# Attention with memory, a rational MLP and a soft mixture of experts on one core: TensorE's steps and final stretch reordered, unused products placed in its waits, and another layout of the expert weights

### What does this kernel compute?

```python
# attention: B, H, S, D = 4, 8, 768, 64; chunks of 32 rows, 16 rows of left and 8 of right context, 8 memory slots
for c in range(S // 32):
    k_full = concatenate([mem_k, k[:, :, l_start:r_end]], axis=2)      # v_full alike
    a = softmax(scale * q_c @ k_full.T)
    out[:, :, c_start:c_end] = a @ v_full
x = out.transpose(0, 2, 1, 3).reshape(3072, 512)
# MLP with a rational activation: w_in 512 x 2048, w_out 2048 x 512
h = x @ w_in
P = a[0] + a[1] * h + a[2] * h**2 + a[3] * h**3
Q = 1.0 + abs(b[0]) * abs(h) + abs(b[1]) * h**2
x = (P / (Q + 1e-6)) @ w_out
# soft mixture of experts: 8 experts, 4 slots each, phi 512 x 32, w1 8 x 512 x 1024, w2 8 x 1024 x 512
logits = x @ phi
d = softmax(logits, axis=0)              # over the 3072 tokens
slot_input = d.T @ x                     # 32 x 512
slot_out[e] = relu(slot_input[e] @ w1[e]) @ w2[e]
c = softmax(logits, axis=1)              # over the 32 slots
result = c @ slot_out
```

### What does the change do?

1. **TensorE's step.** `scores` moves from behind `hidden(n, 0)` to the end of the step and one tile ahead (`scores(n+2)`, after `slots`). For steps 3 to 23 `logits(n-2)` of the step's beginning becomes `logits(n-1)` between `slots(n-2)` and `scores(n+2)`; step 2 holds both. `d_transpose` transposes all 128 rows of `dT`, not 32. ScalarE's `part_copy` moves to the step's beginning.
2. **The drain.** `add_quadrants(23)` is put ahead of `slots(22)`, `logits(23)` ahead of `d_transpose(22)`; VectorE leaves `accumulate(21)` out of step 23 and does it in step 24 behind `running_max(22)`; the second `running_max` comes earlier; ScalarE computes `dT` before `scl` for the last tile; `scl` and `tsum` have two columns.
3. **Unused products.** `spin(count, bank, x)` multiplies a 128 x 128 block by another, float32, into a bank that nothing reads. At the start: 10 before `scores(0, 0)`, 7 after it, 3 after the transposes of p, 5 after `attend`, 3 after `scores(0, 1)`; in the drain 1, 4, 3, 1 and 1; then 3, 3, 3 and 1 in front of the waits for `acc_done`, `accT_sb`, `si_sb` and `siT_sb`.
4. **Buffers and loads.** q, k and v have one buffer each; q and k of tile n are loaded when `scores(n-1)` is done, v of tile n when `attend(n-1)` is done. `xn` is put on `sc`, `rs` on `mx`. The room made is for 7 pieces in `early`; 3 pieces then lie in the room of q, k and v, 16 in `w_hi` and `w_lo`, and the ring has 39 places. At the start `w_in`'s last piece comes before v of tile 1.

```diff
-        qT = sb("qT", [P, 2, HP * P])
-        kw = sb("kw", [P, 2, HP, C, SLOTK])
-        v_in = sb("v_in", [P, 2, C, HP, D + 1])
+        qT = sb("qT", [P, HP * P])
+        kw = sb("kw", [P, HP, C, SLOTK])
+        v_in = sb("v_in", [P, C, HP, D + 1])
...
-        early = sb("early", [P, 2048])
+        early = sb("early", [P, 7168])
...
+            def load_qk(n):
+                need(sp, sc_psum, n)
+                sp.dma_start(qT[:, :], qT_d[n // T, n % T]).then_inc(q_ready, 16)
+                sp.dma_start(kw[:, :, :, :], kw_d[n // T, n % T]).then_inc(k_ready, 16)
+
+            def load_v(n):
+                need(sp, o_psum, n)
+                sp.dma_start(v_in[:, :, :, :], vw_d[n // T, n % T]).then_inc(v_ready, 16)
...
+            for i in range(EARLY, 60):
+                k = i - EARLY
+                if k == 0:
                     sp.wait_ge(sc_psum, N)
+                elif k == 1:
+                    sp.wait_ge(o_psum, N)
+                elif k == 2:
+                    sp.wait_ge(xT_psum, N)
+                elif k < ATT + WF:
+                    if (k - ATT) % 4 == 0:
+                        sp.wait_ge(h_psum, (N - 1) * FC + (k - ATT) // 4 + 1)
...
+            def spin(count, bank, x):
+
+                for _ in range(count):
+                    mm(bank[:, 0:P], x[:, 0:P], x[:, P:2 * P], start=True, stop=True)
...
-                transpose(l_bank(n)[:, 2 * P + NS:2 * P + 2 * NS], dT[0:NS, :]).then_inc(dk_psum, 1)
+                transpose(l_bank(n)[:, 2 * P + NS:3 * P + NS], dT[:, :]).then_inc(dk_psum, 1)
...
-                if nxt:
-                    scores(*nxt)
                 if second:
                     wp_product(2)
-                if prev2 and not last:
-                    if known and n == 2:
-                        pe.wait_ge(wp_sb, 1)
+                if n == 2:
+                    pe.wait_ge(wp_sb, 1)
                     logits(*prev2)
...
-                if prev2:
+                if prev2 and not last:
                     add_quadrants(*prev2)
+                if drain:
+                    pe.wait_ge(h_read, FC * N)
+                    spin_drain(b, t, 1)
...
                 if drain:
+                    spin_drain(b, t, 4)
                     g_transposes(*prev, 3)
+                    spin_drain(b, t, 3)
+                    logits(*prev)
                 if prev2:
                     d_transpose(*prev2)
-                if drain:
-                    logits(*prev)
+                    spin_drain(b, t, 1)
...
+                if drain:
+                    add_quadrants(*prev)
                 if prev2:
                     slots(*prev2)
-
+                if prev and 2 <= n < N:
+                    logits(*prev)
+                if nxt2:
+                    scores(*nxt2)
+
+            pe.wait_ge(consts_done, 2)
+            spin(10, sl, acc)
             pe.wait_ge(const_ready, 16)
             scores(0, 0)
+            spin(7, sl, acc)
             p_transposes(0, 0)
+            spin(3, sl, acc)
             attend(0, 0)
+            spin(5, sl, acc)
             x_transposes(0, 0)
+            scores(0, 1)
+            spin(3, sl, acc)
...
-                if prev2:
+                if prev2 and n <= N:
                     running_max(*prev2)
+                if n == N:
+                    accumulate(*tile(-3))
...
+                if n == N:
+                    running_max(*prev)
...
-                if prev2:
+                if prev2 and n != N - 1:
                     accumulate(*prev2)
```

More of the change, by code:

```diff
@@ L73, in build @@
         cst = sb("cst", [P, cst_d.shape[1]])
-        bm = sb("bm", [P, 2])
-        cq = sb("cq", [P, 1])
         mx = sb("mx", [P, 2, HP])
[L77 to L82, removed]
+        rs = mx
+        few = sb("few", [P, 11])
+        bm, nm, scl, tsum = (few[:, 2 * i:2 * i + 2] for i in range(4))
+        cq, ntm, dsum = (few[:, 8 + i:9 + i] for i in range(3))
+        xn = sc
         w_raw = [x.rearrange("p (k n) -> p k n", n=512)
@@ L106, in build, with place @@
         QUARTER = DM * FE // 4 // P
[L107 to L113, removed]
-        for f in range(FC):
[L115 to L120, removed]
+        QB = 4 * QUARTER
+        in_hi, in_lo, in_att, in_tmp, in_early, in_g, in_wout = ((offset[x] + 31) // 32 * 32 for x in (
+            "w_hi", "w_lo", "qT", "hs", "early", "g", "wout"))
+        EARLY, ATT, WF, LATE, LEFT_G, TMP = 7, 3, 16, 2, 2, 5
+        assert offset["x_hi"] >= in_att + ATT * QB and offset["hs"] >= in_att + (ATT + LATE) * QB
+        assert offset["early"] >= in_tmp + TMP * QB and offset["wout"] >= in_early + EARLY * QB
+        spots = [in_early + QB * i for i in range(EARLY)]
+        spots += [in_att + QB * i for i in range(ATT)]
+        for f in range(FC):
+            spots += [x + QB * (2 * f + i) for i in range(2) for x in (in_hi, in_lo)]
+        spots += [in_att + QB * (ATT + i) for i in range(LATE)]
+        spots += [in_g + QB * i for i in range(LEFT_G)]
+        spots += [in_tmp + QB * i for i in range(TMP)]
+        spots += [in_wout + QB * i for i in range(4)]
+        RING = len(spots)
+        ring = [nc.alloc_sbuf_tensor_at(f"place{i}", [P, QUARTER], f32, offset=o) for i, o in enumerate(spots)]
+        def place(stage, c):
+            return ring[(4 * stage + c) % RING]
         HC = DM // 2
@@ L208, in build @@
         cT_dve = sem("cT_dve")
-        stage_ready = [sem(f"stage_ready{i}") for i in range(SLOTS)]
+        stage_ready = [sem(f"stage_ready{i}") for i in range(16)]
         last_ready = sem("last_ready")
@@ L274, in load_woT @@
                 sp.dma_start(woT[:, kd, :, :], w_outT[kd]).then_inc(woT_ready[kd], 16)
-            load_qk(0, 0)
+            load_qk(0)
             load_w_in(0)
-            load_v(0, 0)
+            load_v(0)
             load_w_in(1)
-            load_qk(0, 1)
+            load_qk(1)
             load_w_in(2)
-            load_v(0, 1)
             load_w_in(3)
+            load_v(1)
             for kd in range(KD):
                 load_woT(kd)
[L286 to L293, removed]
-                    sp.wait_ge(wp_psum, 1)
-                if t > 3:
-                    for f in (2 * t - 8, 2 * t - 7):
-                        sp.dma_start(wout[:, 4 * f:4 * f + 4, :], w_out[:, 4 * f:4 * f + 4, :]).then_inc(wout_ready, 16)
@@ L323, in _ @@
-            sp.wait_ge(stage_used, 15 - SLOTS + 1)
+            for n in range(2, N):
+                load_qk(n)
+                load_v(n)
+                if n < 6:
+                    for i in range(2 * (n - 2), min(2 * n - 2, EARLY)):
+                        load_quarter(i // 4, i % 4)
+                if n == 4:
+                    sp.wait_ge(wp_psum, 1)
+                if 4 <= n < 8:
+                    f = n - 4
+                    sp.dma_start(wout[:, 4 * f:4 * f + 4, :], w_out[:, 4 * f:4 * f + 4, :]).then_inc(wout_ready, 16)
@@ L549, in _ @@
             step(B, 1)
+            spin_drain(B, 2, 3)
             pe.wait_ge(acc_done, N)
@@ L575, in expert_hidden @@
                         i = mm(h_banks[grp][NS * c:NS * c + NS, half, :], siT[:, kd, :],
-                               place[stage][c][:, 512 * half:512 * half + 512], start=kd == 0, stop=kd == KD - 1)
+                               place(stage, c)[:, 512 * half:512 * half + 512], start=kd == 0, stop=kd == KD - 1)
                 i.then_inc(stage_used, 1)
@@ L747, in step @@
                 here, nxt, prev, prev2 = (tile(o) for o in (0, 1, -1, -2))
+                if drain:
+                    part_copy(*prev2)
                 if prev:
@@ L752, in step @@
                     wp_copy()
+                if prev2 and 2 < n < N:
+                    part_copy(*prev2)
                 if here:
@@ L756, in step @@
                     w_high(3)
-                if prev2:
+                if prev2 and n in (2, N + 1):
                     part_copy(*prev2)
@@ L935, in accumulate @@
                 need(dve, acc_done, n)
-                V.scalar_tensor_tensor(out=acc[:, :], in0=acc[:, :], scalar=scl[:, 0:1], in1=sl[:, :],
+                V.scalar_tensor_tensor(out=acc[:, :], in0=acc[:, :], scalar=scl[:, p:p + 1], in1=sl[:, :],
                                        op0=ALU.mult, op1=ALU.add).then_inc(acc_done, 1)
```

101 lines of the change are left out of this document (44 added, 57 removed).

### What did one profiled run look like?

How to read it: one execution, slowest core, us unless ns; L and a number is a source line. 1 busy time by engine, 2 the same in 40 slices (tenths; PEclk the granted TensorE clock), 3 DMA queues, 4 the chain that set the end, 5 groups by cost and what they waited for, 6 DMA issues and landing times.

```text
span 544.1 us, 15702 instructions
## 1 busy us (share of the span) xinstructions
PE 511.5 (94%) x6508; PEld 373.2 (69%) x6508; DVE 444.9 (82%) x824; ACT 408.6 (75%) x775; POOL 0.2 (0%) x4
## 2 busy tenths in 40 slices
PE   2899999999999999999999999999999999679993
PEld 1657777877777777778777777777777777424552
DVE  5797898999899899999988999999899998451243
ACT  1777989888888888898888889888988898511122
POOL 0000000000000000000000000000000000000000
PEclk9999999999999999999999999999999999779997
DMA  8982462113302220321022112202220249989998
GB/s 345 428 328 96 160 252 98 38 64 99 98 19 83 99 92 8 100 98 74 27 100 98 35 66 99 100 5 96 99 91 10 80 156 339 412 331 367 408 412 360
DMA packets 23398, 85.29 MB, mean 157 GB/s; under 512 B 2592, under 2 KB 2720, under 8 KB 21408
## 3 DMA queue, kind: packets, MB, share of 16 engines
q1 hardware_dynamic: 23184, 84.09, 40.8%
q10 hardware_dynamic: 144, 0.20, 0.1%
HBM read 77.99 MB, written 6.29 MB: 155 GB/s over the span
## 4 chain that ended last, share of the span: by engine, by line
PE 89%; DVE 5%; ACT 2%; issue 1%; DMA 1%; DVEq 0%; SPq 0%; ACTq 0%
PE hb L405 17%; PE hb L407 16%; PE hb L406 16%; PE gb L344 9%; PE sl L452 4%; PE at L344 4%; PE mb L429 4%; PE at L382 3%; PE at L358 3%; PE hb L613 1%; PE at L575 1%; PE hb L575 1%; PE sl L561 1%; PE mb L344 1%; PE mb L437 1%
## 5 line engine op out<-in xcount | busy, mean ns | idle before, releaser
L405 PE MATMUL hb<-w_hi,x_hi 128*128 128x512 f32 x384 | 163.0, 424 | 1.5 <-DVE x_lo L886 1.5
L407 PE MATMUL hb<-w_hi,x_lo 128*128 128x512 f32 x384 | 152.1, 396 | 0.0
L406 PE MATMUL hb<-w_lo,x_hi 128*128 128x512 f32 x384 | 151.6, 395 | 0.0
L405 PEld LDWEIGHTS hb<-w_hi,x_hi 128*128 128x128 f32 x384 | 72.7, 189 | 33.0 <-issue 20.3
L407 PEld LDWEIGHTS hb<-w_hi,x_lo 128*128 128x128 f32 x384 | 72.4, 189 | 17.0
L895 DVE SCALAR_TENSOR_TENSOR qq<-h,bm,ab 128x512 f32<-128x512 f32 x96 | 71.8, 748 | 12.5 <-ACT h L694 12.5
L406 PEld LDWEIGHTS hb<-w_lo,x_hi 128*128 128x128 f32 x384 | 73.0, 190 | 12.1
L692 ACT ACTIVATE hs<-hb 128x512 f32<-128x512 f32 x96 | 56.5, 589 | 28.3 <-PE hb L407 28.2
L699 ACT ACTIVATE qq<-qq,cq 128x512 f32<-128x512 f32 x96 | 69.9, 728 | 10.4 <-DVE qq L895 10.3
L900 DVE SCALAR_TENSOR_TENSOR tt<-tt,cst,hs 128x512 f32<-128x512 f32 x96 | 72.1, 751 | 3.4
L910 DVE SCALAR_TENSOR_TENSOR g<-tt,cst,qq 128x512 f32<-128x512 f32 x96 | 71.5, 746 | 2.1
(11 more groups left out here) (152 smaller groups left out, 534.5 us busy)
## 6 DMA issues: line engine op xcount, KB each, us to landing
place<-w SPq DMA_DIRECT2D x60, 512.0 KB, 8.3
v_in<-v_windows SPq DMA_DIRECT2D x24, 520.0 KB, 5.5
kw<-k_windows SPq DMA_DIRECT2D x24, 512.0 KB, 4.6
qT<-q_t SPq DMA_DIRECT2D x24, 256.0 KB, 3.0
wout<-w_out_t SPq DMA_DIRECT2D x4, 1024.0 KB, 21.0
wout<-w_out SPq DMA_DIRECT2D x4, 1024.0 KB, 8.5
g<-w_in SPq DMA_DIRECT2D x3, 1024.0 KB, 9.2
out_dram<-o_c SPq DMA_DIRECT2D x6, 512.0 KB, 5.1
```

Source lines behind the costliest of these rows:

```text
L405: mm(o, x_hi[:, p, xs], w_hi[:, f, kd, :], start=kd == 0, stop=False)
L406: mm(o, x_hi[:, p, xs], w_lo[:, f, kd, :], start=False, stop=False)
L407: i = mm(o, x_lo[:, p, xs], w_hi[:, f, kd, :], start=False, stop=kd == KD - 1)
```

### What were the times without the change?

| what | value |
|---|---|
| runs, median | 548.36 us |
| lowest of the 3 runs | 548.18 us |
| highest | 2702.29 us |
| the profiled execution | 545.95 us |
| its span (first to last instruction) | 544.1 us |
| granted TensorE clock, mean over the span | 0.982 |
| bytes moved | 85.29 MB, mean 157 GB/s |

### What happened to the run time?

New time over old: 0.9711, so faster.

The changed kernel takes 531.52 us (median of 4 runs, 531.48 to 532.19) against 548.27 us (4 runs: 545.93, 548.18, 548.36 and one of 2702.29): ratio 0.9711, 95% interval 0.968 to 0.9743. The forecast was 534.5, range 530.5 to 541.5.

The account below looks back on a forecast made before the run. TensorE's own sequence bounds the steps, transfers nearly the end. Steps 7.8, start 0.2 and drain 5.8 give 13.8 us: span 544.1 to 530.3, 532.1 with 1.85 around it, forecast 534.5 with 2.4 to the median; range 530.5 to 541.5.

Parts of the forecast that it names:

- rival 4: Better than forecast: all 9.1 in the steps, 1.5 at the start, 5.8 in the drain; 532.0 us, chance 0.10.
- The steps: 24 steps, fewer tile-shape changes: 5.5 from `d_transpose`, 3.6 from `scores` and `logits`; 7.8 of 9.1 taken, bounds 2.2 and 9.1.
- The order: Moving `scores` and `logits` in TensorE's step saves tile-shape changes: 0.18 us in 20 steps, 3.6.
- The 1.3 taken off for VectorE and ScalarE: In the steps, 1.3 of the 9.1 us saved lost to waits of these two engines.
- rival 1: Steps hardly get shorter, as VectorE or ScalarE takes over: 2.2 us instead of 7.8, 540.1; chance 0.18.
- The start: Kernel start: with the clock up 1.5 us faster, but w_in's third piece lets only 0.2 through; bounds -1.0 and +1.5.
- The drain on TensorE: Last tile to the experts, at upper-level prices: experts reached at 481.0 instead of 487.81, 6.8 us earlier.
- rival 2: The clock falls in the drain despite the unused products: 3 of the 6.8 us left on TensorE, 537.3; chance 0.15.
- The transfers: Drain: transfers end last; two pieces fewer (2.5), pauses gone (2.3), 1.0 at the end: 5.8 us, bounds 2.5 and 7.5.
- my own signs: Prediction wrong if a step stays above 18.5 us, drain clock below 0.9, or TensorE waits for a piece or q, k.
- Rival 3: In the step, ScalarE's later copy of gT makes the early `logits` wait, 1 us a step: 555 us, chance 0.05.
- Single buffers: In the step, loads of q, k and v stay hidden and cost nothing; with the cover gone 4.6 us a step.

Follow-up runs that it names:

- run 4: The changed kernel with `d_transpose` over 32 rows again; 536.4 us, ratio 0.98.
- run 6: The kernel before with `d_transpose` over all 128 rows and nothing else; 541.6 us, ratio 0.991.
- run 5: The changed kernel with the old order of `scores` and `logits`, and `part_copy` behind `hidden_reads` again; 537.81 us, ratio 0.9845.
- run 2: The changed kernel without the unused products at the start; 531.57 us, ratio 0.9711.
- run 10: The changed kernel measured and profiled once more, with no edit; 531.83 us, ratio 0.9707.
- run 1: The changed kernel without the unused products in the drain; 531.16 us, ratio 0.9717.
- run 7: The kernel before with 28 unused products in the waits of its drain and nothing else; 542.7 us, ratio 0.9923.
- run 3: The changed kernel with 4 held weight pieces instead of 7; 535.83 us, ratio 0.9798.
- run 8: The kernel before with 56 unused 128*128 transposes in the waits of its drain; 541.79 us in a single execution.
- run 9: The changed kernel with one more expert piece loaded ahead of the last tile, instead of behind its product; 531.37 us, ratio 0.9723.

### Why was the prediction right?

The direction, the size and the parts hold: forecast -13.8, and -14.4 between the two profiled executions. That the sum comes so close is in part luck: the steps gave 2.1 more than forecast, and the tail 1.6 less. The median fell by 16.8 and lies 3.0 under the forecast. Of these, 2.4 are a term of its own: I took it that the runs of the changed kernel lie as far above its profiled execution as those of the kernel before, and they lie at it (531.52 and 531.50). So the time came out near the 532.0 of rival 4, but not by its terms, as neither the 1.5 of the start nor the whole 5.8 of the transfers came. The 530.5 of the range also takes 7.2 for the drain, where the working bounds it at 7.5.

- *The steps, 7.8 of 9.1.* Measured -10.2 up to the last `slots`, 0.3 of it at the start, so 9.9. `d_transpose` was right to the hundredth (0.25, runs 4 and 6), in 21 steps rather than 22. The order was put at 0.18 and is 0.23 by the step, 0.29 by run 5: I had charged the lone group of g transposes 0.43, and it takes 0.35. The 1.3 taken off for VectorE and ScalarE was wrong. But for the 0.38 in the last tile's step no wait of TensorE appears in steps 3 to 23, and VectorE goes from 92% to 94% of it. This was rival 1, and the trace is against it.
- *The start, 0.2 of 1.5.* Right, and for the stated reason: 0.3 measured, and runs 2 and 10 show that the landing of w_in's third piece hides the clock of the first products. The size is chance: 0.18 of it is this landing, at 17.30 here and at 17.60 and 17.72 in runs 10 and 2, and in run 10 nothing of the 0.3 is left. The price of a product, bounded at 4.3 us for ten, was 4.56.
- *The drain on TensorE, 6.8.* Measured 5.7. The products are not what was missed: the 4 in front of the fourth g transposes were charged with 0.6, and run 1 has 0.66 for all. Nor is the clock, which is up. What is too small are the handoffs between the engines. From the last `slots`, the end of `logits(23)` was put at 8.0 and is at 8.34; the copy of the partial sums and `add_quadrants` were put at 0.7 and take 1.03 (459.66 to 460.69); the acc transposes were put at 12.5 and start at 13.35, the w_out product at 13.7 and starts at 14.69, the experts at 19.5 and start at 20.58.
- *Why the clock stays up.* I had it from the products. Run 7 shows that products can do it in the old order (26.3 to 21.8); run 1, that in the new order they are not needed in the profiled execution. The lower clock of rival 2 doesn't appear in the profiled execution.
- *The transfers, 5.8.* The bound was named rightly: run 3 shows it, and in run 1 it swallows what TensorE gains. By my own signs TensorE should not have waited for a piece; it does, by 0.35. The size was off: 4.2 remain of the last two stages of the table. The end, from which 1.0 was to be gained, lost 1.5 us, 0.35 in the wait for the last piece and 1.2 in the last stores, which take 9.99 from the first of them to the end before and 11.16 after. In eight of the nine other profiles of the changed kernel and its variants these take 9.5 to 10.4, so most of the 1.2 belongs to this execution; what makes it isn't shown.
- *Rival 3* (the early `logits` waits): no such wait. *Single buffers:* no wait for q, k or v in a step.

### What carries over to other kernels?

When an engine is busy all the time, look at the distances between starts at each change of tile shape: regrouping products of one shape, and making a small transpose as wide as its neighbours, took 0.5 us of an 18.6 us step with more columns of work than before. In a stretch of handoffs, shorten the waits first and look at the clock again before filling them; what is put into a wait delays what follows as soon as it outlasts it. And a tail in which weights stream at full rate pays nothing for a faster engine beyond the transfers' own end: 0.66 us saved on TensorE came back as a wait for the last piece (run 1). There each 0.5 MB held ahead of it was worth 1.2 us of the span (run 3), as long as it is the transfers for which TensorE waits.

### What did the runs show of the hardware that was not expected?

- Transposes in the waits hold the clock at 1.00 as products do (run 8).
- The clock held at 1.00 with TensorE busy for 2.04 of 4 us in one stretch (run 1), and in another execution fell to 0.50 behind a single wait of 1.85 us (run 9), where the changed kernel has the same wait and no fall.
- A narrow (32-row) transpose of 32 columns costs 0.25 us more, with the changes of shape around it, than one of 128 rows and 128 columns in a group of its kind (runs 4 and 6).
